# Preparing the second MLP's weights: three reloaded raw buffers, w_out split in place, a wider spacing, and another order of the first splits

**Profiler page.** How to read it: one execution, slowest core, us unless ns; L and a number is a source line. 1 busy time by engine, 2 the same in 40 slices (tenths; PEclk the granted TensorE clock), 3 DMA queues, 4 the chain that set the end, 5 groups by cost and what they waited for, 6 DMA issues and landing times.

```text
span 740.0 us, 15444 instructions
## 1 busy us (share of the span) xinstructions
PE 699.8 (95%) x6686; PEld 621.1 (84%) x6686; DVE 325.2 (44%) x615; ACT 232.9 (31%) x499; POOL 233.8 (32%) x214
## 2 busy tenths in 40 slices
PE   6999999999999999999564899999999999999998
PEld 5777888888888888887453799899999999999998
DVE  3364554415443444325444213456534555345540
ACT  5465333323322333334333434212132211412112
POOL 5799322304232223301101215422242223422220
PEclk9999999999999999999887799999999999999999
DMA  9874122211122122036676638767633767247202
GB/s 314 257 229 138 52 73 73 73 56 59 59 69 73 51 73 73 23 128 240 237 255 243 218 124 326 303 227 273 236 137 111 269 238 273 91 135 274 101 1 85
DMA packets 26658, 115.96 MB, mean 157 GB/s; under 512 B 3040, under 2 KB 6368, under 8 KB 23008
## 3 DMA queue, kind: packets, MB, share of 16 engines
q1 hardware_dynamic: 26592, 115.00, 44.6%
HBM read 90.60 MB, written 24.38 MB: 155 GB/s over the span
## 4 chain that ended last, share of the span: by engine, by line
PE 81%; DMA 7%; DVE 4%; ACT 3%; POOL 2%; issue 1%; SPq 0%; ACTq 0%; DVEq 0%
PE psum L475 25%; PE psum L476 24%; PE psum L477 24%; DMA attention<-wb 5%; PE psum L514 2%; PE psum L492 2%; PE psum L485 2%; DMA attention<-qk 2%; DVE attention L665 1%; ACT attention L865 1%; PE psum L502 1%; PE psum L523 1%; DVE gate L737 1%; ACT psum L865 1%; DMA xy<-wa 1%
## 5 line engine op out<-in xcount | busy, mean ns | idle before, releaser
L475 PE MATMUL psum<-x_split,weights_split 128*128 128x512 f32 (+1 forms) x320 | 123.5, 386 | 15.1 <-DVE gate L737 15.0
L1018 POOL TENSOR_TENSOR second_split<-xy,second_split 128x384 fp32r<-128x384 f32 x72 | 76.2, 1080 | 181.3 <-ACT second_split L865 181.3
L1018 POOL TENSOR_TENSOR h_split<-gate,h_split 128x512 fp32r<-128x512 f32 (+1 forms) x40 | 47.0, 1174 | 234.8 <-ACT h_split L865 234.8
L476 PE MATMUL psum<-x_split,weights_split 128*128 128x512 f32 (+1 forms) x320 | 120.0, 375 | 0.0
L477 PE MATMUL psum<-x_split,weights_split 128*128 128x512 f32 (+1 forms) x320 | 120.0, 375 | 0.0
L475 PE MATMUL psum<-second_split,weights_split 128*128 128x384 f32 x324 | 108.5, 335 | 1.6 <-ACT xy L865 1.6
L477 PE MATMUL psum<-second_split,weights_split 128*128 128x384 f32 x324 | 108.4, 335 | 0.0
L476 PE MATMUL psum<-second_split,weights_split 128*128 128x384 f32 x324 | 108.4, 334 | 0.0
L475 PEld LDWEIGHTS psum<-x_split,weights_split 128*128 128x128 f32 x320 | 61.8, 193 | 29.2 <-DVE gate L737 17.1
L475 PE MATMUL psum<-h_split,product_split 128*128 128x512 f32 (+1 forms) x160 | 61.5, 384 | 12.1 <-POOL h_split L1018 12.1
L477 PEld LDWEIGHTS psum<-x_split,weights_split 128*128 128x128 f32 x320 | 61.5, 192 | 10.8
(11 more groups left out here) (96 smaller groups left out, 1213.0 us busy)
## 6 DMA issues: line engine op xcount, KB each, us to landing
weights_split<-units_split SPq DMA_DIRECT2D x27, 1792.0 KB, 7.3
units_split<-attention SPq DMA_DIRECT2D x18, 896.0 KB, 4.1
xy<-wa SPq DMA_DIRECT2D x40, 256.0 KB, 4.9
attention<-qk SPq DMA_DIRECT2D x16, 576.0 KB, 4.3
attention<-v_win SPq DMA_DIRECT2D x16, 384.0 KB, 3.5
attention<-wb SPq DMA_DIRECT2D x24, 256.0 KB, 4.4
attention<-v_down SPq DMA_DIRECT2D x16, 320.0 KB, 3.1
wo_dram<-attention SPq DMA_DIRECT2D x6, 512.0 KB, 3.2
```

Of the source, the lines that this page charges most:

```text
L475: pe.matmul(out, lhs[:, 0], rhs[:, 0], start=first, stop=False, skip_group_check=read_between)
L476: pe.matmul(out, lhs[:, 0], rhs[:, 1], start=False, stop=False, skip_group_check=read_between)
L1018: return pool.tensor_tensor(out, full, high.bitcast(F32), ALU.subtract)
```

**Starting point.**

| what | value |
|---|---|
| time of three executions | 742.15, 738.75, 741.24 us (median 741.24) |
| the profiled execution | 741.78 us, span in the trace 740.0 us |
| TensorE busy | 699.8 us (95%), granted clock 0.982 on average |
| VectorE, ScalarE, GpSimd busy | 325.2, 232.9, 233.8 us |
| low part on GpSimd, 128x512 and 128x256 forms together | 1174 ns each |
| low part on GpSimd, 128x384 | 1080 ns each |
| store of a prepared piece to DRAM | 896 KB, 4.1 us to landing, 18 times |
| load of a raw piece | 256 KB, 4.4 us to landing, 24 times |
| `w_out` stored to DRAM in the same form | 512 KB, 3.2 us, 6 times; read back once |

**Reference program.**

```python
def reference(**kw):                                   # 4 x 8 heads, 576 positions, head size 64, fp32
    attn = out_down_repeated(q, k, v) + out_local(q, k, v)      # pooled by 4, and a band of |i - j| < 4
    x = attn.transpose(0, 2, 1, 3).reshape(2304, 512)
    x = ((x @ w1) * (x @ w2) @ w3) @ w_out             # first MLP, d_ff 1024
    h = np.maximum(np.maximum(x @ u1, x @ u2), x @ u3) # second MLP (moe2_*), d_ff 768
    return h @ u_out
```

**Change tried.** The preparation covers only the 18 pieces of sums (`PREPS`), with three raw buffers in place of two. A raw buffer is reloaded as soon as its sums are made (`s_made`), before the store of the finished piece is issued; before, it was reloaded after the low part was made and the store issued. The pieces stand 2.6 parts apart in the lists in place of 2, and begin 4 parts later; the high and low steps stand 1.6 and 2.1 parts behind the copy, in place of 1 and 1.3. The six tiles of `w_out` no longer go through DRAM: each is loaded into a 512-column buffer in `spare`, split by ScalarE and GpSimd straight into `wo_t` during units 1 to 6 of the second MLP's first group, and TensorE waits for the sixth low part before the first output product. `Y_STEPS` has splits and differences in another order: E1, T1, T3, E2, E5, T2, E7, E6, T4, E4, E3 (before: E1, T1, T3, E5, T2, E6, E2, T4, E7, E4, E3); it also sets the places in SBUF and the order for the later groups.

```diff
--- before.py
+++ after.py
@@ -65,12 +65,13 @@
 
 LHS = {1: 4, 2: 5, 3: 0, 4: 6, 5: 1, 6: 2, 7: 3}
 
-Y_STEPS = [(kind, e, kp) for kind, e in (("E", 1), ("T", 1), ("T", 3), ("E", 5), ("T", 2), ("E", 6), ("E", 2), ("T", 4),
-                                         ("E", 7), ("E", 4), ("E", 3)) for kp in range(KP)]
+Y_STEPS = [(kind, e, kp) for kind, e in (("E", 1), ("T", 1), ("T", 3), ("E", 2), ("E", 5), ("T", 2), ("E", 7), ("E", 6),
+                                         ("T", 4), ("E", 4), ("E", 3)) for kp in range(KP)]
 Y_SPLIT = {(e, kp): i for i, (e, kp) in enumerate((e, kp) for kind, e, kp in Y_STEPS if kind == "E")}
 Y_MADE = {(e, kp): i for i, (e, kp) in enumerate((e, kp) for kind, e, kp in Y_STEPS if kind == "T")}
 
-PREPS = UPS * KP + F2
+PREPS = UPS * KP
+RAWS = 3
 
 
 
@@ -170,7 +171,7 @@
 
 def preparations(late):
 
-    return [PROLOGUE + PARTS * 2 + 45 + 2 * n + late for n in range(PREPS)]
+    return [PROLOGUE + PARTS * 2 + 49 + 2.6 * n + late for n in range(PREPS)]
 
 
 def first_activations(late):
@@ -303,14 +304,14 @@
                 for i in range(2)]
         p1_sb, p16_sb, (p167_sb,) = ([sums[:, HALF * (2 * i + k):HALF * (2 * i + k + 1)] for k in range(min(2, 5 - 2 * i))]
                                      for i in range(3))
+        raw_wo = spare[:, 0:DM]
         out_sb = [spare[:, 0:HALF], p167_sb]
 
 
-        raw_b = [att[:, DM * i:DM * (i + 1)] for i in range(2)]
-        ready_b = [att[:, 2 * DM + 2 * PART_W * i:2 * DM + 2 * PART_W * (i + 1)] for i in range(2)]
+        raw_b = [att[:, DM * i:DM * (i + 1)] for i in range(RAWS)]
+        ready_b = [att[:, RAWS * DM + 2 * PART_W * i:RAWS * DM + 2 * PART_W * (i + 1)] for i in range(2)]
         made_b = [psum[:, 512 * (4 + 2 * i):512 * (6 + 2 * i)] for i in range(2)]
         units_dram = nc.dram_tensor("units_split", (UPS, P, UNIT_W), F32, kind="Internal").ap()
-        wo_dram = nc.dram_tensor("wo_dram", (P, F2 * 2 * DM), F32, kind="Internal").ap()
 
 
         stage_a = [xy[:, T * (i // 3) + S + 512 * (i % 3):T * (i // 3) + S + 512 * (i % 3 + 1)] for i in range(SLOTS)]
@@ -318,10 +319,10 @@
         qk_in = sem("qk_in")
         v_in, v4_in = sem("v_in"), sem("v4_in")
         wa_in = [sem(f"wa_in{i}") for i in range(SLOTS)]
-        wb_in = [sem(f"wb_in{i}") for i in range(2)]
+        wb_in = [sem(f"wb_in{i}") for i in range(RAWS)]
         made_out = [sem(f"made_out{i}") for i in range(2)]
         ring_in = [sem(f"ring_in{i}") for i in range(RING)]
-        wo_in = sem("wo_in")
+        wo_in, wo_hi, wo_lo = sem("wo_in"), sem("wo_hi"), sem("wo_lo")
         out_stored = [sem(f"out_stored{i}") for i in range(2)]
 
         w_out_hi, w_out_lo = sem("w_out_hi"), sem("w_out_lo")
@@ -429,38 +430,40 @@
             sp.wait_ge(x_ready, UNITS)
 
             def load_raw(n):
-                sp.dma_start(raw_b[n % 2], wb[n]).then_inc(wb_in[n % 2], 16)
+                ge(sp, s_made, n - RAWS + 1)
+                sp.dma_start(raw_b[n % RAWS], wb[n]).then_inc(wb_in[n % RAWS], 16)
 
             def store_ready(n):
                 sp.wait_ge(wb_lo, n + 1)
-                if n < UPS * KP:
-                    to, width = units_dram[n // KP, :, 2 * PART_W * (n % KP):2 * PART_W * (n % KP + 1)], 2 * PART_W
-                else:
-                    f = n - UPS * KP
-                    to, width = wo_dram[:, 2 * DM * f:2 * DM * (f + 1)], 2 * DM
-                sp.dma_start(to, ready_b[n % 2][:, 0:width]).then_inc(made_out[n % 2], 16)
+                sp.dma_start(units_dram[n // KP, :, 2 * PART_W * (n % KP):2 * PART_W * (n % KP + 1)],
+                             ready_b[n % 2]).then_inc(made_out[n % 2], 16)
+
+            def load_wo(f):
+                ge(sp, wo_lo, f)
+                sp.dma_start(raw_wo, wb[PREPS + f]).then_inc(wo_in, 16)
 
             def load_unit(u):
                 ge(sp, l3_done, done(u - RING, 3) if u >= RING else 0)
                 sp.dma_start(ring_t[u % RING].bitcast(F32), units_dram[u % UPS]).then_inc(ring_in[u % RING], 16)
 
-            load_raw(0)
-            load_raw(1)
+            for n in range(RAWS):
+                load_raw(n)
+            load_wo(0)
             for n in range(PREPS):
+                if n + RAWS < PREPS:
+                    load_raw(n + RAWS)
                 store_ready(n)
-                if n + 2 < PREPS:
-                    load_raw(n + 2)
             for i in range(2):
                 sp.wait_ge(made_out[i], 16 * PREPS // 2)
             for u in range(RING):
                 sp.wait_ge(mlp_done, GROUPS * (NB - 1) + (8, 14, 16, 16)[u])
                 load_unit(u)
-            sp.wait_ge(mlp_done, GROUPS * NB)
-            sp.dma_start(wo_t[:, :].bitcast(F32), wo_dram).then_inc(wo_in, 16)
             for s in range(SUPER):
                 for u in range(UPS * s, UPS * (s + 1)):
                     if u + RING < UPS * SUPER:
                         load_unit(u + RING)
+                    if u + 1 < F2:
+                        load_wo(u + 1)
                 for g in range(2 * JO):
                     sp.wait_ge(out_ready, 2 * JO * s + g + 1)
                     t = HALF * (2 * s + g % 2)
@@ -637,8 +640,7 @@
                 for u, e in pair_products()[:-2]:
                     pair_product(UPS * s + u, e)
                 if s == 0:
-                    pe.wait_ge(wo_in, 16)
-                    pe.wait_ge(wb_lo, PREPS)
+                    pe.wait_ge(wo_lo, F2)
                 else:
                     pe.wait_ge(out_ready, 2 * JO * (s - 1) + 6)
                 fourth_layer(s, 0, [0, 1])
@@ -737,10 +739,8 @@
                 dve.tensor_tensor(at, at, bank(2 * (f % 2) + 1)[:, 0:TN[n]], ALU.mult).then_inc(h_ready, 1)
 
             def combine(n):
-                if n >= UPS * KP:
-                    return
                 made = made_b[n % 2].rearrange("p (e c) -> p e c", e=8)
-                raw = raw_b[n % 2].rearrange("p (e c) -> p e c", e=4)
+                raw = raw_b[n % RAWS].rearrange("p (e c) -> p e c", e=4)
                 dve.wait_ge(raw_copied, n + 1)
                 dve.tensor_tensor(made[:, 1, :], made[:, 7, :], raw[:, 2, :], ALU.add).then_inc(s1_made, 1)
                 dve.tensor_tensor(made[:, 3, :], made[:, 4, :], raw[:, 3, :], ALU.subtract)
@@ -750,10 +750,9 @@
                 dve.tensor_tensor(made[:, 0, :], raw[:, 1, :], made[:, 2, :], ALU.subtract).then_inc(s_made, 1)
 
             def low_wb(n):
-                full, width = (made_b[n % 2], PART_W) if n < UPS * KP else (made_b[n % 2][:, DM:], DM)
+                ready = ready_b[n % 2].bitcast(F32R)
                 dve.wait_ge(wb_hi, n + 1)
-                low(ready_b[n % 2][:, width:2 * width].bitcast(F32R), full[:, 0:width],
-                    ready_b[n % 2][:, 0:width].bitcast(F32R)).then_inc(wb_lo, 1)
+                low(ready[:, PART_W:], made_b[n % 2][:, 0:PART_W], ready[:, 0:PART_W]).then_inc(wb_lo, 1)
 
             def make_y(s, i, kp):
                 b11, b12, b21, b22 = (y_place(s, 2 * kp + k, n) for k in range(2) for n in range(2))
@@ -783,7 +782,7 @@
             for step in in_order(unit_jobs(["qk_sum", "down_max", "local_max", "scale_down", "scale_local", "x_out"]),
                                  product_out(), after_parts("H"),
                                  [(at, ("COMBINE", n)) for n, at in enumerate(preparations(0.5))],
-                                 [(at, ("LOW_WB", n)) for n, at in enumerate(preparations(1.3))],
+                                 [(at, ("LOW_WB", n)) for n, at in enumerate(preparations(2.1))],
                                  [x for x in first_activations(0.2) if x[1][0] == "T"]):
                 run[step[0]](*step[1:])
 
@@ -928,17 +927,19 @@
                 if n < 2:
                     act.wait_ge(x_ready, UNITS)
                 ge(act, wb_lo, n - 1)
-                act.wait_ge(wb_in[n % 2], 16 * (n // 2 + 1))
-                copy(made_b[n % 2][:, DM:], raw_b[n % 2]).then_inc(raw_copied, 1)
+                act.wait_ge(wb_in[n % RAWS], 16 * (n // RAWS + 1))
+                copy(made_b[n % 2][:, DM:], raw_b[n % RAWS]).then_inc(raw_copied, 1)
 
             def high_wb(n):
-                full, width = (made_b[n % 2], PART_W) if n < UPS * KP else (made_b[n % 2][:, DM:], DM)
-                if n < UPS * KP:
-                    act.wait_ge(s_made, n + 1)
-                else:
-                    act.wait_ge(raw_copied, n + 1)
+                act.wait_ge(s_made, n + 1)
                 ge(act, made_out[n % 2], 16 * (n // 2))
-                copy(ready_b[n % 2][:, 0:width].bitcast(F32R), full[:, 0:width]).then_inc(wb_hi, 1)
+                copy(ready_b[n % 2][:, 0:PART_W].bitcast(F32R), made_b[n % 2][:, 0:PART_W]).then_inc(wb_hi, 1)
+
+            def split_wo(f):
+                act.wait_ge(wo_in, 16 * (f + 1))
+                if f == 0:
+                    act.wait_ge(mlp_done, GROUPS * NB)
+                copy(wo_t[:, 2 * DM * f:2 * DM * f + DM], raw_wo).then_inc(wo_hi, 1)
 
```

(12 more changed lines are left out.)

**Estimate beforehand.** TensorE was taken to set the time nearly everywhere, except in the first MLP's last full batch, where the preparation holds it. 741 - 38 + 4 = 707, plus 2 for traffic: 709 us, range 702 to 719.

**After the run.** The kernel now needs 4.9% less time.

The kernel after the change takes 704.4 us (median of four, 704.16 to 704.64) where the kernel before takes 740.9 us in the same comparison: the ratio is 0.951, with a 95% interval of 0.9487 to 0.9533. The profiled execution has a span of 702.5 us, against 740.0 us.

A forecast was written before the change was run, and what follows sets the result against it.

The forecast's parts named there:

- E6: A step in the `Y_STEPS` order, not a run: it now comes late and may add a wait; order charged 0.
- That the last full batch holds the loss, and its size: Last full batch of the first MLP: 36 us lost from 340 to 410 us, about 2 us more just after.
- That the reload in series is the cause: Preparation: a raw buffer is loaded only after its piece's low part, so 4.4 us of landing stand in series with splits.
- Three buffers, reloaded at the sums: Raw buffers after the change: over two pieces' time is left for a 4.4 us load, so it is hidden.
- 4.0 us a piece in the gate parts, and 4 us charged: 12 pieces at 4.0 us against 3.4 us: lists some 7 us late, about half hidden by bank slack, 4 us charged.
- 2 us for traffic: Loads and stores of the pieces: 1152 KB a piece in 3.6 us, about 320 GB/s against 237, adds 2 us.
- 0 for `w_out`: Six pieces fewer, no w_out round trip: its splits fall where ScalarE and GpSimd idle, 0 us.
- 0 for the order of the splits: First activations: the new order may remove most of a 1.6 us wait, or add one; charged 0.

**Why the prediction was right, and where its account was short.**

The kernel went from 740.9 to 704.4 us; forecast were 709 us and a range of 702 to 719. A piece is one of the 18 sets of summed and split weights that are prepared beside the first MLP, copied, combined, split and stored. The main cause of the gain: in the gate parts of the last full batch (32 parts of six matmuls) the kernel before asked for 16 pieces of the preparation, and each took 4.8 to 4.9 us; the change asks for 12, since they stand 2.6 parts apart in place of 2, and each takes 3.7 us, since the load of its raw blocks is hidden. VectorE and ScalarE run their lists in order, so each piece that came late held the gate and split steps of the first MLP behind it, and TensorE waited for those. TensorE's waits from 300 us on were 28.7 us before and are 1.4 us after, and the granted clock of 340 to 410 us went from 0.84 to 1.00.

How both factors act is told by a sum that uses no slack. A matmul of 512 columns starts every 0.227 us (three in 0.68 us along the chain after), so the gate parts are 32 x 6 x 0.227 = 43.5 us of TensorE's work.

| kernel | pieces in the gate parts | us each | pieces less 43.5 us | measured loss |
|---|---|---|---|---|
| before | 16 | 4.88 | 34.6 us | 36.5 us over the changed kernel |
| changed, but the old positions | 16 | 3.47 | 12.0 us | 14.2 us over it (718.6 us) |
| changed, but two raw buffers reloaded late | 12 | 4.57 | 11.3 us | 11.3 us over it (715.7 us) |
| changed, with a second, half-size store behind each store | 12 | 4.20 | 6.9 us | 7.7 us over it (712.1 us) |
| changed | 12 | 3.69 | 0.8 us | 0.6 us of waits in that batch |
| two buffers reloaded late, pieces 3.5 parts apart | 9 | 4.85 | 0.2 us | none in that batch |

The pieces are counted from their positions, the places of their steps on TensorE's list of parts; the time of one is from the first to the last copy of raw blocks, over 17, and before it is half of a pair's 9.76 us (counted as in the other rows it is 4.79 us, and the sum 33.2 us). Each run's own time of a piece goes in, so the sum explains the loss rather than forecasts it. That it fits so well is in part luck. It leaves out the slack of the banks (how far the PSUM buffers let TensorE run ahead of the other engines), which was not measured, and the lowered clock. The clock's share can be read from TensorE's busy time for the same 6686 matmuls, 689.5 us in the changed kernel: it was 10.3 us more before, 4.2 us more with the old positions and 3.4 us more with the late reload. The positions moved as one: a wider spacing, a start 4 parts later and new places of the high and low steps. By the count it is the spacing that matters, since 16 pieces would stand in the gate parts with the later start alone, but this was not run.

Step by step:

- **That the last full batch holds the loss, and its size.** Right. The prediction had 38 us, of which 36 from 340 to 410 us at 0.217 us a matmul. That figure counts matmuls which reach over the edges of a window; they start every 0.227 us, so 156 are 35.4 us of work and 34.6 us were lost there. With the 2 us just after it is about 37 us, and the whole gain was 36.5 us.
- **That the reload in series is the cause.** The prediction held that the load of a raw buffer, 4.4 us, stood in series with the splits and so made the whole loss. That was half right, and the forecast stood because the change also did the other half. With the new reload alone the kernel took 719.0 us, 22 us less; with the new positions alone 726.3 us, 15 us less; with everything but the reload 715.7 us. A reload in series costs nothing where the list leaves it time: with the late reload and pieces 3.5 parts apart TensorE was busy 50.00 of 50 us in the batch that had lost most (the kernel took 710.3 us, and what it lost stood in the short last batch, where four pieces then lay). The prediction counted with 12 pieces after the change, but never priced the 16 of before, and so put on the load what belonged to both.
- **Three buffers, reloaded at the sums.** Right that the load is hidden. Either would do beside the rest of the change: 704.9 us with the third buffer and the late reload, 704.8 us with two buffers and the earlier reload.
- **4.0 us a piece in the gate parts, and 4 us charged.** The prediction added combine, high and low to 3.15 us and gate steps of 0.85 us, set that against 3.4 us of TensorE's work between two pieces, and took half of the lateness of 12 pieces as a loss. The lateness was mis-sized, the largest error of the sum. Its three steps add up to 3.0 us, and low parts with no gate step between them started 3.01 us apart. Pieces came 3.69 us apart on average; 4.0 us holds only for stretches such as 356.17 to 368.19 us, where three low parts on VectorE are followed by the next after 12.02 us with two gate steps between. The last gate step of the batch started at 372.21 us, and TensorE waited 0.6 us, since the first output parts need only the earlier low parts. So 0.6 us stand in place of 4.
- **2 us for traffic.** Wrong: the stores landed in 3.9 us where they had taken 4.1, at 312 GB/s. (The 320 GB/s of the prediction came from 3.6 us a piece, where its own sum had 4.0.) More traffic did cost time. With a second store of half a piece behind each store the DMA share was 0.97 at 371 GB/s, loads landed in 5.3 us and the kernel took 712.1 us, 7.7 us more. ScalarE waited 21.5 us there, in 12 waits, for the added store to free its buffer, so how much of the 7.7 us is crowding stays open. The Trainium skill, "DMA: Bandwidth & Descriptors", section "Where 436 GB/s comes from", gives about 358 GB/s as the limit of one core's memory side and 435 as that of the fabric; the mixed reads and writes of this run, at 371 GB/s for 60 us, stood a little above the first, so that figure was no limit for this core here, and the changed kernel stays below both in this stretch.
- **0 for `w_out`.** Right for its splits: TensorE has no wait on them, and those of GpSimd (1.29 us each) and ScalarE (0.63 us each) fall into idle time. What the split in place is worth depends on company. Alone it brought nothing (741.0 us); with reload and positions already changed it brought 1.9 us (706.8 against 704.8 us), because six pieces more would stand in the last batch, whose parts take half as long; and with the late reload and the wide positions 10.6 us (726.3 against 715.7 us, which differ in the order of the first splits too).
- **0 for the order of the splits.** Right within what can be measured: 704.8 us with the old order. It trades one wait of 1.6 us for two with 0.8 us in all.

With the 37 us that were there and 0.6 us for what still waits the sum is 704.5 us. The forecast lay 4.6 us above the measured time: 3.4 us too much for lateness and 2 us for traffic, less the 1 us by which the loss before was put too high.

**What to carry to other kernels.**

Where side work is placed by position into in-order lists, compare two numbers before anything else: the time one piece takes on its slowest chain, and the time the busiest engine takes for the parts between two pieces. If the first is larger, every piece adds about the difference to the main work, and there are two cures, a shorter chain and a wider spacing. What they bring does not add up: here the faster reload alone brought 22 us, all the rest of the change alone 25 us, and both 36.5 us. A second means to hide the same load brought nothing more. Work that leaves the preparation pays only if its place is one that somebody waited at: taken out behind the bottleneck it brought nothing, and once the bottleneck had been spread to there it brought 2 to 11 us.

**What the runs showed of the hardware that was not expected.**

About a quarter of the loss was no wait at all. From 400 to 410 us before, TensorE ran 1.22 us, with a granted clock of 0.55 over the stretch, and when its work came back the matmuls of 512 columns took 0.43 us each, the 1.2 GHz level, until 414.45 us:

```profile
409.39 0.79 PE psum L475
410.19 0.43 PE psum L476
...
414.03 0.43 PE psum L476
414.45 0.36 PE psum L477
414.81 0.23 PE psum L475
```

TensorE counted as busy for 42.80 us from 340 to 410 us, for 35.4 us of work at full clock, so 7.4 us there and about 2 us behind it were lost to the lower level. The whole program says the same: for the same 6686 matmuls TensorE was busy 699.8 us before and 689.5 us after, 10.3 us less. Together with 27.3 us less of waits that makes up the 37.5 us by which the span shrank. This agrees with the Trainium skill, "TensorE: Matmul & The Clock Gate", section "What's actually happening": the array runs at half rate by default, and activity releases it. With two raw buffers reloaded late, TensorE was busy 41.43 us from 340 to 390 us and the granted clock was 0.93; in the changed kernel it was busy 49.41 us there and the clock 1.00. In the first of these the clock fell only after a while: from 370 to 380 us it was still 1.00 with 6.33 us busy, from 380 to 390 us it was 0.66 with 6.26 us busy.
